# Copies of the first batch's values issued by GpSimd, expert weights loaded kind by kind, and another order inside the lone attention steps

## The edit

- The copies of batch 0's values are issued by GpSimd, with a semaphore of their own, those of the first half behind the setting up of the global keys of pair 0, those of the second half in step 4. Those of batches 1 to 3 stay with SyncE.
- The ring of query and key buffers has 4 places, not 3.
- The expert weights have a semaphore for each kind (query, key, value with gate, output). For batch 1 the order of loads is: query and key weights, the first half's values, value and output weights, then the third pair.
- The weights are split from step 11 on, not 9; the last four pieces (output weights) fall into steps 17 and 18. The users of the weights and of the buffers that share their memory wait for the pieces that they need.
- In the lone steps TensorE weighs and scores ahead of the turn and the turn back, ScalarE takes the exponentials ahead of keeping the turned queries, and VectorE divides (`norm`) ahead of the maxima, with the keys last.

```diff
@@ -80,12 +80,13 @@
 STRING = 22 * SG
-RING = 3
+RING = 4
 K_AT, Q_AT, G_AT = {0: 1, 4: 2, 6: 3, 10: 4}, {1: 1, 5: 2, 7: 3, 11: 4}, {3: 1, 9: 2}
...
 IDENTITIES, MASKS, POOL_SET = 4, 8, 10
-V_LOADS, V_COPIES, RAW_LOADS = 11, 6, 15
-SPLIT_FROM, SPLIT_PER = 9, 2
+V_LOADS, V_COPIES = 11, 6
+RAW_LOADS = (4, 4, 5, 2)
+SPLIT_FROM, SPLIT_PER = 11, 2
 
...
@@ -190,9 +191,11 @@
     a.g_loaded, a.v_loaded, a.v_copied = ([M.sem(f"{kind}{i}") for i in range(2)] for kind in ("g_loaded", "v_loaded", "v_copied"))
+    a.v_spread = [M.sem(f"v_spread{i}") for i in range(2)]
     a.k_loaded, a.q_loaded = ([M.sem(f"{kind}_loaded{i}") for i in range(RING)] for kind in ("k", "q"))
     a.pool_set, a.dve_set = M.sem("pool_set"), M.sem("dve_set")
-    a.raw_loaded, a.split_step, a.w_split = M.sem("raw_loaded"), M.sem("split_step"), M.sem("w_split")
+    a.raw_loaded = [M.sem(f"raw_loaded_{kind}") for kind in "qkvo"]
+    a.split_step, a.w_split = M.sem("split_step"), M.sem("w_split")
     a.g_turned, a.k_turned, a.q_turned = M.sem("g_turned"), M.sem("k_turned"), M.sem("q_turned")
...
@@ -283,49 +286,54 @@
 
-    def copy_v(b, hf):
-
-        if b == 0 and hf == 0:
-            sp.wait_ge(a.pool_set, POOL_SET)
-        sp.wait_ge(a.v_loaded[hf], 16 * V_LOADS * (b + 1))
-        for to, n, w, count, at, src in ((0, 64, 5, 5, 64, 0), (64, 32, 5, 5, 0, 0), (96, 32, 5, 4, 32, 1),
-                                         (0, 32, 10, 4, 96, 0), (32, 32, 10, 4, 0, 0), (64, 64, 10, 4, 32, 1)):
-            sp.dma_start(a.VW[to:to + n, hf, w:w + count, :, :],
-                         a.VW[at:at + n, hf, src:src + count, :, :]).then_inc(a.v_copied[hf], 16)
-
-    def load_weights():
-        for kind, w in enumerate((moe_wq, moe_wk)):
-            for x in range(4):
-                sp.dma_start(e.raw_qk[:, kind, :, x, :], w[x, :, :].rearrange("(c p) k -> p c k", p=P)).then_inc(a.raw_loaded, 16)
+    def load_projection(kind):
         for x in range(4):
-            sp.dma_start(e.raw_v[:, :, DH * x:DH * x + DH], moe_wv[x, :, :].rearrange("(c p) k -> p c k", p=P)).then_inc(a.raw_loaded, 16)
-        sp.dma_start(e.raw_v[:, :, 4 * DH:4 * DH + 4], moe_w_gate.rearrange("(c p) e -> p c e", p=P)).then_inc(a.raw_loaded, 16)
+            sp.dma_start(e.raw_qk[:, kind, :, x, :], (moe_wq, moe_wk)[kind][x, :, :].rearrange("(c p) k -> p c k", p=P)
+                         ).then_inc(a.raw_loaded[kind], 16)
+
+    def load_values_and_outputs():
+        for x in range(4):
+            sp.dma_start(e.raw_v[:, :, DH * x:DH * x + DH], moe_wv[x, :, :].rearrange("(c p) k -> p c k", p=P)).then_inc(a.raw_loaded[2], 16)
+        sp.dma_start(e.raw_v[:, :, 4 * DH:4 * DH + 4], moe_w_gate.rearrange("(c p) e -> p c e", p=P)).then_inc(a.raw_loaded[2], 16)
         for k in range(2):
-            sp.dma_start(e.raw_o[:, k, :], moe_wo[2 * k:2 * k + 2, :, :].rearrange("r k n -> (r k) n")).then_inc(a.raw_loaded, 16)
+            sp.dma_start(e.raw_o[:, k, :], moe_wo[2 * k:2 * k + 2, :, :].rearrange("r k n -> (r k) n")).then_inc(a.raw_loaded[3], 16)
 
...
     load_pair(2)
-    copy_v(0, 0)
     load_global(0, 1)
...
     load_pair(3)
-    copy_v(0, 1)
     for b in range(1, B):
...
         if b == 1:
-            load_weights()
-        load_pair(4 * b + 2)
-        load_v(b, 0)
-        copy_v(b, 0)
+            load_projection(0)
+            load_projection(1)
+            load_v(b, 0)
+            load_values_and_outputs()
+            load_pair(4 * b + 2)
+        else:
+            load_pair(4 * b + 2)
+            load_v(b, 0)
+        copy_v(sp, a, b, 0)
         load_global(b, 1)
...
         load_v(b, 1)
-        copy_v(b, 1)
+        copy_v(sp, a, b, 1)
+
+
+def copy_v(queue, a, b, hf):
+
+    copied = a.v_copied[hf] if b else a.v_spread[hf]
+    queue.wait_ge(a.v_loaded[hf], 16 * V_LOADS * (b + 1))
+    for to, n, w, count, at, src in ((0, 64, 5, 5, 64, 0), (64, 32, 5, 5, 0, 0), (96, 32, 5, 4, 32, 1),
+                                     (0, 32, 10, 4, 96, 0), (32, 32, 10, 4, 0, 0), (64, 64, 10, 4, 32, 1)):
+        queue.dma_start(a.VW[to:to + n, hf, w:w + count, :, :],
+                        a.VW[at:at + n, hf, src:src + count, :, :]).then_inc(copied, 16)
 
...
@@ -500,7 +508,7 @@
         if v == 0:
-            pe.wait_ge(a.v_copied[hf], 16 * V_COPIES * (b + 1))
+            pe.wait_ge(a.v_copied[hf] if b else a.v_spread[hf], 16 * V_COPIES * max(b, 1))
         if shared(t):
...
@@ -630,8 +638,8 @@
         for n in split_at(t):
-            if n == 0:
-                act.wait_ge(a.raw_loaded, 16 * RAW_LOADS)
+            if n % 4 == 0:
+                act.wait_ge(a.raw_loaded[n // 4], 16 * RAW_LOADS[n // 4])
             nc.scalar.activation(keep.pieces[n][1], keep.pieces[n][0], ACT.Copy).then_inc(a.split_step, 1)
...
@@ -924,14 +932,16 @@
             pe.wait_ge(keep.x_lo, DC * b + DC)
-            if not b:
-                pe.wait_ge(a.w_split, len(keep.pieces))
+        if not b and s < 3:
+            pe.wait_ge(a.w_split, 4 * s + 4)
         if s in (0, 1, 3, 4):
...
         elif 5 <= s < 9 and b:
+            if b == 1 and s == 5:
+                pe.wait_ge(a.w_split, len(keep.pieces))
             output(b, 2 * (s - 5))
...
@@ -964,6 +974,8 @@
             act.wait_ge(e.weighed, MIXED * b + u)
+        else:
+            act.wait_ge(a.w_split, len(keep.pieces))
         if u == TAIL:
...
@@ -983,6 +995,8 @@
         act.wait_ge(e.v_done, 5 * b + t + 1)
+        if t == 0 and not b:
+            act.wait_ge(a.w_split, 12)
         if t == 0 and b:
...
@@ -993,6 +1007,8 @@
         if u == 0:
+            if not b:
+                act.wait_ge(a.w_split, 8)
             act.wait_ge(e.gate_step, 13 * b + 6)
...
@@ -1072,6 +1088,8 @@
             dve.wait_ge(e.weighed, MIXED * b + u)
+        else:
+            dve.wait_ge(a.w_split, len(keep.pieces))
         n = P * (4 if u == TAIL else expert_unit(u)[1] + 1)
...
@@ -1235,9 +1253,14 @@
                 at.keys_global(-1)
+                at.keys_global(0)
+                copy_v(pool, a, 0, 0)
                 ex.set_up()
                 for t in range(STEPS):
-                    at.keys_global(t)
+                    if t:
+                        at.keys_global(t)
+                    if t == 4:
+                        copy_v(pool, a, 0, 1)
                     if shared(t):
...
@@ -1253,10 +1276,10 @@
                     if not shared(t):
+                        at.weigh(t)
+                        at.scores(t)
                         at.turn(t)
                         at.turn_back(t)
-                        at.weigh(t)
-                        at.scores(t)
                         continue
...
@@ -1271,15 +1294,15 @@
             def _(act):
-                at, ex = attention_scalar(nc, act, keep, a, e, keep.banks), experts_scalar(nc, act, keep, e)
+                at, ex = attention_scalar(nc, act, keep, a, e, keep.banks), experts_scalar(nc, act, keep, a, e)
                 act.wait_ge(a.dve_set, 2)
...
                     if not shared(t):
+                        at.exps(t)
                         at.keep_turned(t)
-                        at.exps(t)
                         at.keep_out(t)
...
@@ -1297,15 +1320,15 @@
             def _(dve):
-                at, ex = attention_vector(nc, dve, keep, a, e, keep.banks), experts_vector(nc, dve, keep, e)
+                at, ex = attention_vector(nc, dve, keep, a, e, keep.banks), experts_vector(nc, dve, keep, a, e)
                 at.set_up(True)
...
                     if not shared(t):
+                        at.norm(t)
+                        at.maxima(t)
                         at.keep_keys(t)
-                        at.maxima(t)
-                        at.norm(t)
                         at.split_lo(t)
...
```

More of the change, by code:

```diff
@@ L948, in experts_tensor, with experts_scalar @@
     return steps
-def experts_scalar(nc, act, keep, e):
+def experts_scalar(nc, act, keep, a, e):
     ps_S, ps_P, ps_W, ps_Y = keep.bank_S, keep.bank_U, keep.bank_W, keep.bank_Y
@@ L1055, in experts_scalar, with experts_vector @@
     return steps
-def experts_vector(nc, dve, keep, e):
+def experts_vector(nc, dve, keep, a, e):
     E = 4
@@ L1401, in _ @@
             def _(act):
-                ex = experts_scalar(nc, act, keep, e)
+                ex = experts_scalar(nc, act, keep, a, e)
                 def mix_high(n):
@@ L1426, in _ @@
             def _(dve):
-                ex = experts_vector(nc, dve, keep, e)
+                ex = experts_vector(nc, dve, keep, a, e)
                 def mix_low(n):
```

## The computation

```python
# attention: B=4, H=8, 512 local and 32 global rows, head size 64, window +-32
out_g = sm(scale * q_g @ k_all.T) @ v_all
s_ll  = where(|i-j| <= 32, scale * q_l @ k_l.T, -1e9);  s_lg = scale * q_l @ k_g.T
out_l = sm([s_lg, s_ll]) @ [v_g, v_l]
x = heads merged: (4, 544, 512)
# experts: E=4, Hd=64, top 2 of x @ w_gate, softmax of the two as weights
for e in range(4):
    a = sm(causal(scale * (x @ wq[e]) @ (x @ wk[e]).T))
    out += weight_e * (a @ (x @ wv[e]) @ wo[e])
# channel mix
xk, xr = mu * x + (1 - mu) * x_shifted_by_one_row
return sigmoid(xr @ w_r) * (relu(xk @ w_k) ** 2 @ w_v)
```

## Baseline

| | us |
|---|---|
| median of 3 runs | 648.93 |
| lowest, highest | 643.89, 650.75 |
| profiled execution, its own time | 646.07 |
| its span | 644.4 |
| TensorE busy in the span | 576.7 (90%) |
| VectorE, ScalarE, GpSimd busy | 320.4, 276.2, 100.2 |
| mean granted TensorE clock | 0.968 |

### Its profile

How to read it: one execution, slowest core, us unless ns; L and a number is a source line. 1 busy time by engine, 2 the same in 40 slices (tenths; PEclk the granted TensorE clock), 3 DMA queues, 4 the chain that set the end, 5 groups by cost and what they waited for, 6 DMA issues and landing times. The chain is left out here.

```text
span 644.4 us, 15116 instructions
## 1 busy us (share of the span) xinstructions
PE 576.7 (90%) x6100; PEld 479.1 (74%) x6100; DVE 320.4 (50%) x791; ACT 276.2 (43%) x721; POOL 100.2 (16%) x172
## 2 busy tenths in 40 slices
PE   5776799877999978999699869899999999999998
PEld 3454588555887756877497539798989889898986
DVE  5365625666356554474418440873537444353411
ACT  2366735656356464465434452533223141321401
POOL 2004400312103121022316370300000000000000
PEclk9997889998999989999999788999999999999999
DMA  7787633405134050000122130000000000000000
GB/s 158 182 197 170 156 84 89 101 21 135 35 75 99 18 117 1 2 3 1 44 57 67 52 113 1 1 34 0 34 17 17 33 1 34 17 17 20 15 34 17
DMA packets 75429, 36.53 MB, mean 57 GB/s; under 512 B 68320, under 2 KB 68320, under 8 KB 75360
## 3 DMA queue, kind: packets, MB, share of 16 engines
q1 hardware_dynamic: 75360, 35.56, 21.9%
HBM read 21.77 MB, written 4.46 MB: 41 GB/s over the span
## 5 line engine op out<-in xcount | busy, mean ns | idle before, releaser
L39 PE MATMUL bank_S<-XH,w_kL 128*128 128x256 f32 (+1 forms) x288 | 81.7, 284 | 2.1 <-issue 1.1
L1559 ACT ACTIVATE square<-bank_S 128x512 f32<-128x512 f32 (+1 forms) x36 | 20.6, 574 | 142.2 <-PE bank_S L41 138.9
L40 PE MATMUL bank_S<-XL,w_kH 128*128 128x256 f32 (+1 forms) x288 | 81.2, 282 | 0.0
L41 PE MATMUL bank_S<-XH,w_kH 128*128 128x256 f32 (+1 forms) x288 | 81.2, 282 | 0.0
L39 PEld LDWEIGHTS bank_S<-XH,w_kL 128*128 128x128 f32 x288 | 55.0, 191 | 3.1 <-issue 1.6
L40 PEld LDWEIGHTS bank_S<-XL,w_kH 128*128 128x128 f32 x288 | 55.0, 191 | 0.4
L41 PEld LDWEIGHTS bank_S<-XH,w_kH 128*128 128x128 f32 x288 | 55.0, 191 | 0.0
L39 PE MATMUL bank_W<-w_vH,HL 128*128 128x512 f32 x136 | 53.1, 391 | 0.7 <-DVE HL L1608 0.7
L40 PE MATMUL bank_W<-w_vL,HH 128*128 128x512 f32 x136 | 53.0, 390 | 0.0
L41 PE MATMUL bank_W<-w_vH,HH 128*128 128x512 f32 x136 | 53.0, 390 | 0.0
L1618 DVE TENSOR_TENSOR square<-square 128x512 f32<-128x512 f32 (+1 forms) x36 | 24.7, 688 | 43.4 <-ACT square L1559 43.3
(11 more groups left out here) (242 smaller groups left out, 1434.3 us busy)
## 6 DMA issues: line engine op xcount, KB each, us to landing
out_dram<-gate SPq DMA_DIRECT2D x17, 256.0 KB, 2.0
QKn<-in_k_l_dram SPq DMA_DIRECT2D x32, 128.0 KB, 2.9
QKn<-in_q_l_dram SPq DMA_DIRECT2D x32, 128.0 KB, 2.8
VW<-in_v_l_dram SPq DMA_DIRECT2D x40, 96.0 KB, 2.2
VW<-VW SPq DMA_DIRECT2D x24, 130.0 KB, 3.6
VW<-VW SPq DMA_DIRECT2D x8, 325.0 KB, 3.5
VW<-VW SPq DMA_DIRECT2D x8, 260.0 KB, 4.4
raw_b<-in_moe_w_k_dram SPq DMA_DIRECT2D x8, 256.0 KB, 3.5
```

The source lines that it names most:

```text
L39: nc.tensor.matmul(out, al, bh, start=(starts and k == 0), stop=False)
L40: nc.tensor.matmul(out, ah, bl, start=False, stop=False)
L41: last = nc.tensor.matmul(out, ah, bh, start=False, stop=(ends and k == n - 1))
```

## Expected

Before the first projection TensorE was taken to wait in turn on transfers, ScalarE and VectorE, after it to be nearly full. 4 + 1.5 + 2.5 + 1 - 0.5 - 0.5 = 8 us, from 648.9 to about 641, range 635 to 648.

## Timing with the edit

Change in run time: -0.98%.

| | before | changed |
|---|---|---|
| median, us | 649.23 (20 runs) | 643.85 (20 runs) |
| lowest, highest | 643.83, 654.6 | 638.3, 649.5 |
| profiled execution, its span | 646.07, 644.4 | 648.12, 646.4 |

The ratio is 0.9902, 95% interval 0.9878 to 0.9926. That is 6.4 us by the ratio, 5.4 us by the medians and 4.3 us by the means of all runs (648.7 and 644.4). The ratio leaves out runs over 1.5% above the fastest of their kernel as slow, six of the 20 changed and by the same rule one of the 20 before, and so it flatters the change a little. The profiled execution of the changed kernel is one of its longer ones (4.3 us over its median) and that of the kernel before one of its shorter ones, so the two spans can't be compared; the lone steps can, and a second profile of the changed kernel (639.93 us) follows with the experiments.

A forecast was written before the change was run, and what follows sets the result against it.

The forecast's parts named there:

- The wait for all expert weights goes: Lone step 9: ScalarE's 4.45 us stand on the last expert weights, and TensorE's 3.93 us with it, goes; 4 us gained.
- The queue no longer blocked by the first copies: Transfer queue in the lone steps: no longer blocked by the first copies, it helps remove step 9's wait, within those 4 us.
- The clock (1.5 us): Lone steps: the slow clock after step 9's wait, 0.66 in that slice, goes with the wait; about 1.5 us gained.
- Weighing and scoring first: Lone steps: six turn-back waits on xn, 5.2 us, go, 2.5 us kept; other waits on exponentials shrink by about 1 us.
- Step 3's weighing at 23 to 25 us: Lone step 3: global rows come earlier, but weighing needs copied values on shared engines; nothing gained there, 0.5 us lost.
- the stall of step 15: Lone step 15: batch 1's copies, now behind the last weights and a pair, stall it; 5 us lost, outside the sum.
- the way to the other side: Lone steps: GpSimd's copies get half the engines or less; steps 3 and 15 lose 7 and 5 us; about 653 us.
- Four pieces moved into shared steps: Shared steps after the lone ones: four weight pieces move into them; 0.5 us lost.
- That a gain passes to the end nearly one for one: After the first projection: TensorE is busy nine tenths and more, no work removed, so the lone steps' gain reaches the end.

## Afterwards

### Why the prediction was right in the sum and where a term was missing

The forecast was 8 us, from 648.9 to 641, with 635 to 648 as the range; measured were 5.4 us by the medians, 4.3 by the means and 6.4 by the ratio of 0.9902 (0.9878 to 0.9926). The greatest chance, 0.56, stood on faster by over 1%; the 0.98% measured lies just short of that line, and the interval spans it. The main cause of the outcome: the lone attention steps, which run ahead of the experts' first projection, reached step 15 of 17 some 10 us earlier (10.4 and 9.8 us in two profiles), but the copies of batch 1's values were issued only 2.7 and 3.5 us earlier. TensorE stood 7.6 and 5.0 us for these copies, with the clock at 0.50 behind that, and the first projection came only 2.4 and 3.9 us earlier (77.48 and 76.07 us, before 79.92).

- **The wait for all expert weights goes (4 us): right.** ScalarE stood 4.45 us at step 9 for the last weights. With a semaphore for each kind and the splitting two steps later, it doesn't wait. With the transfers changed and the old order kept, step 11's transposes came at 50.12 us instead of 54.84, 4.7 us.
- **The queue no longer blocked by the first copies: hardly so.** GpSimd issued those copies, and SyncE began batch 1's first pair at 27.10 us, before at 33.83. Yet it reached the first weights at 37.94 us (36.95 in the second profile), before at 38.23. Two loads of these pairs took it 1.6 to 3.5 us to issue, before about 1.06; the transfer engines were 0.98 busy between 30 and 40 us, before 0.87.
- **The clock (1.5 us): not seen ahead of the first projection.** The slow slice between 50 and 60 us went, 0.66 to 0.99. But between 50 and 80 us the mean granted clock was 0.77 in both profiles of the changed kernel and 0.83 before, because the clock fell to 0.50 behind the wait of step 15.
- **Weighing and scoring first (3.5 us with ScalarE's part): right up to step 15.** The changed kernel had step 15's transposes at 57.72 and 58.39 us, and with the old order at 62.91: 4.5 to 5.2 us. But with the order alone, without the changed transfers, ScalarE stood 10.68 us for the weights instead of 4.45, and the kernel gained 0.42% in all: a faster step gains only where no transfer is due.
- **Step 3's weighing at 23 to 25 us: right.** It came between 23.2 and 24.6 us in five profiles with GpSimd's copies. In the two kernels with the new order in which SyncE issues the copies ahead of its further loads, it came at 21.42 and 22.20. The copy that took longest took 6.9 us to land, 4.4 before.
- **The missing term: the stall of step 15.** The forecast had it, at 5 us, but as the way to the other side, on the ground that the change puts batch 1's copies behind the last weights and a pair of queries and keys. They stood behind the same 30 loads before: eleven of the values themselves and 19 of weights and of the third pair. It was the steps that moved, past a queue that moved by 2.7 to 3.5 us. So the stall belonged in the sum: the stretches before showed the transfer engines 0.6 to 0.9 busy all through the lone steps, and the last of the six copies was issued by 63.5 us. With some 4 us to land (the median of such copies there), that is 67.5 us by an estimate, only 2 us ahead of the weighing at 69.46 us. With those values neither loaded nor copied, the wait was gone, the clock in that stretch 1.00, the first projection at 69.70 us, and the ratio to before 0.9744 (0.9629 to 0.9859). With the copies alone moved ahead of the last weights, the weighing came at 61.13 us, and TensorE then stood 5.57 us for the global rows next in the queue: first projection at 77.57. In that one profile, the wait only passed to the next transfer.
- **A term nobody priced: VectorE keeps the keys last.** Behind step 16 TensorE waits 1.5 to 2.4 us for the keys, in all profiles with the new order, because they stand behind VectorE's maxima of the global rows. The old order had 2.0 to 2.3 us at nearly the same place, for the divide ahead of step 17's weighing. So at the last lone step the order exchanges one wait for the other and wins nothing.
- **Four pieces moved into shared steps (0.5 us): not seen as a wait.** From the first projection to the first copy of the experts' results, the changed kernel took 61.8 and 62.3 us (77.48 to 139.3, 76.07 to 138.4), before 63.2 (79.92 to 143.1). The clock between 80 and 90 us was 1.00 against 0.83. So 3.8 to 4.7 us of the gain are seen by 139 us.
- **That a gain passes to the end nearly one for one: not tested sharply.** What was won at the first projection, 2.4 to 3.9 us, was not lost behind it, for 4.3 to 6.4 us were won in all. By 139 us it was 3.8 to 4.7 us; where the rest, at most 2.6 us, comes from stays open. Behind the first projection, the spans of eight profiles, of kernels with the same work there, run from 562.1 to 570.5 us. The changed kernel alone gave both 562.1 (mean clock 0.956) and 568.9 (0.942). One profile of each can't place 2 us in that part.

That the time came out in the range owes something to luck, to two errors that offset each other: the steps won 10.4 us by step 15, more than the 8 forecast, and the stall, 7.6 or 5.0 us, was left out of the sum.

### What to carry to other kernels

When an order or a semaphore makes a stretch faster, go down the transfer queue and ask at what time each later transfer can land, at the rate that the page shows; the gain ends at the first one that was only just in time before. Moving one transfer ahead in a full queue can move the wait to its neighbour, as it did here in one profile. Fewer transfers helped: without 17 of them (eleven loads and six copies) the first projection came 6.4 to 7.8 us earlier. An earlier start of the whole queue wasn't tested. And read a kernel whose clock changes by stages at a milestone of the trace, such as the first projection, before comparing whole spans.

### What was not expected of the hardware

Two profiles of the same kernel, with mean granted clocks of 0.956 and 0.942, differ by 6.8 us behind the first projection, more than the whole change is worth. In the lone steps the traces show what TensorE did while the clock was low. With batch 0's copies issued by SyncE, where TensorE was busy 1.03 of 10 us, the granted clock between 60 and 70 us was 0.50; in the kernel without the loads and copies of batch 1's first values, busy 7.15 us there, it was 1.00. A block of 32 weighing products takes 1.09 us at the slow level and 0.66 at the fast one, so a wait with such a stretch behind it costs more than its own length.

The profile shows a granted clock of 1.00 from its start to the first change on record, and that isn't what TensorE had. In the kernel before, all stretches up to 50 us have 1.00, but the same block of 32 products took this long:

```profile
23.03 1.09 PE L525 MATMUL bank_Y<-VW,PTs 128*32 128x65 f32 x32
28.09 1.10 PE L525 MATMUL bank_W<-VW,PTs 128*32 128x65 f32 x32
34.22 0.66 PE L525 MATMUL bank_Y<-VW,PTs 128*32 128x65 f32 x32
```

By these durations TensorE was at the slow level until about 32 us. In the changed kernel it left that level at about 15 us, fell back while it waited for step 3's values, and rose again at about 29 us; only the fall and the second rise are in its clock. Taken at 0.5 up to 32 us, the mean clock of the kernel before would be about 0.94 and not 0.968 (an estimate from these rows). So the mean clocks of different kernels can't be compared as they stand.

Copies issued by GpSimd and loads issued by SyncE share the transfer engines: with both under way, the median landing of the 130 KB copies between 12 and 20 us was 5.1 us, and 3.5 to 3.7 us where SyncE issued them ahead of its loads. The loads took longer as well: SyncE's 96 KB loads of values in that stretch took 6.0 us, against a median of 2.2 us in the whole kernel before. No run separates this from what GpSimd's own way of issuing may cost. The Trainium skill, "DMA: Bandwidth & Descriptors", in the part on queues, rings and completion order, says that each engine takes turns between its queues packet by packet; the trace agrees with such a sharing, by those landing times, though no run here shows single packets.
